# Attention, gated MLP and top-2 experts on one core: first head pair assembled from two queues, transfers of the other pairs reordered

### Which function is being tuned?

```python
B, H, S, D = q.shape                     # 2, 8, 768, 64; proj is 64 x 6
q_bits = (np.einsum('bhsd,dk->bhsk', q, proj) > 0).astype(np.int64)
k_bits = (np.einsum('bhsd,dk->bhsk', k, proj) > 0).astype(np.int64)
q_bucket = np.sum(q_bits * powers, axis=-1)
k_bucket = np.sum(k_bits * powers, axis=-1)
mask = q_bucket[:, :, :, None] == k_bucket[:, :, None, :]
scores = scale * np.matmul(q, k.transpose(0, 1, 3, 2))
scores = np.where(mask, scores, -1000000000.0)
scores = scores - np.max(scores, axis=-1, keepdims=True)
attn = np.exp(scores)
attn = attn / (np.sum(attn, axis=-1, keepdims=True) + 1e-09)
return np.matmul(attn, v).astype(np.float32)
...
x = ...                                  # attention rows, 1536 x 512
h = x @ w_in; g = h * (1.0 / (1.0 + np.exp(-1.702 * h))); x = g @ w_out
...                                      # router, top 2 of 8 experts, relu(x @ w1[e]) @ w2[e]
```

### Which lines change?

For the first pair, K is loaded on ScalarE's queue, `proj` is the first load on SyncE's, ScalarE makes QHI directly from Q, and VectorE makes QLO with the scale in the same operation. SyncE copies each part into set 0 when that part is ready; ScalarE's queue copies the parts of set 1. TensorE runs 24 products of the identity matrix before it waits for anything but the identity, and then makes the bucket products of the high parts before those of the low parts. For all pairs the mask rows count on semaphores of their own, and the parts alone (96 in place of 128 counts) release GpSimd's split of the next pair. For pairs 1 to 7 the store of the sums comes before the parts of set 0, and the mask rows of set 0 come before the load of the sums, V and Q. K of the next pair waits for the split of this pair's K, not for the copies. Weight chunks follow odd pairs.

```diff
--- before.py
+++ after.py
@@ -278,6 +278,8 @@
         pair_low = sem("pair_low")
         asm_a = sem("asm_a")
         asm_b = sem("asm_b")
+        masks_a_in = sem("masks_a_in")
+        masks_b_in = sem("masks_b_in")
         s_ready = sem("s_ready")
         max_ready = sem("max_ready")
         e_ready = sem("e_ready")
@@ -415,8 +417,7 @@
                 sp.dma_start(QF[:, :], qt[p]).then_inc(q_loaded, 16)
 
             def load_k(p):
-                at_least(sp, asm_a, 128 * p)
-                at_least(sp, asm_b, 128 * p)
+                at_least(sp, k_low, p)
                 at_least(sp, pair_scaled, p - 2)
                 sp.dma_start(KF[:, :], kt[p]).then_inc(k_loaded, 16)
 
@@ -450,11 +451,11 @@
 
             def masks_a(p):
                 sp.wait_ge(bits_ready, 2 * (p + 1))
-                place(QB[0], SHARE, BITS, mask_rows(0, 0), asm_a)
+                place(QB[0], SHARE, BITS, mask_rows(0, 0), masks_a_in)
                 sp.wait_ge(keys_ready, 2 * (p + 1))
-                place(KB[0], SHARE, BITS, mask_rows(0, 1), asm_a)
-
-            def all_b(p):
+                place(KB[0], SHARE, BITS, mask_rows(0, 1), masks_a_in)
+
+            def parts_b(p):
                 at_least(sp, s_ready, 2 * QT * p)
                 place(QA[1], C, QHI, C, asm_b)
                 place(QA[1], A, QLO, C, asm_b)
@@ -462,13 +463,18 @@
                 place(KA[1], A, KHI, C, asm_b)
                 place(QB[1], A, QHI, C, asm_b)
                 place(KB[1], A, KHI, C, asm_b)
-                place(QB[1], SHARE, BITS, mask_rows(1, 0), asm_b)
-                place(KB[1], SHARE, BITS, mask_rows(1, 1), asm_b)
-
-            def spread_sums(p):
+
+            def masks_b(p):
+                place(QB[1], SHARE, BITS, mask_rows(1, 0), masks_b_in)
+                place(KB[1], SHARE, BITS, mask_rows(1, 1), masks_b_in)
+
+            def store_sums(p):
 
                 sp.wait_ge(sums_turned, p + 1)
                 sp.dma_start(sums[p], TURNED[0:2 * QT, :]).then_inc(sums_stored, 16)
+
+            def load_sums(p):
+
                 sp.wait_ge(sums_stored, 16 * (p + 1))
                 for n, rows in enumerate((A, C)):
                     sp.dma_start(RSP[rows, :].rearrange("p (a b) -> p a b", b=P),
@@ -485,29 +491,45 @@
                              src[bass.ds(r, CH // width * P), :].rearrange("(a p) f -> p a f", p=P))\
                   .then_inc(raw_loaded[slot][n], 16)
 
+            sp.dma_start(PSF[:, :, :].rearrange("p w r -> p (w r)"), proj).then_inc(proj_loaded, 16)
             load_q(0)
-            load_k(0)
-            sp.dma_start(PSF[:, :, :].rearrange("p w r -> p (w r)"), proj).then_inc(proj_loaded, 16)
+            sp.wait_ge(q_high, 1)
+            place(QA[0], A, QHI, A, asm_a)
+            place(QB[0], A, QHI, A, asm_a)
+            sp.wait_ge(k_high, 1)
+            place(KA[0], C, KHI, A, asm_a)
+            place(KB[0], A, KHI, A, asm_a)
+            sp.wait_ge(q_low, 1)
+            place(QA[0], C, QLO, A, asm_a)
+            sp.wait_ge(k_low, 1)
+            place(KA[0], A, KLO, A, asm_a)
+            masks_a(0)
+            masks_b(0)
             load_v(0)
+            load_q(1)
+            load_k(1)
             load_chunk(0, 0, w_in[:, 0:F], w_out, 0, 0)
-            for p in range(PAIRS):
+            for p in range(1, PAIRS):
+                if p >= 2:
+                    store_sums(p - 2)
                 parts_a(p)
+                masks_a(p)
                 if p >= 2:
-                    spread_sums(p - 2)
-                if p:
-                    load_v(p)
+                    load_sums(p - 2)
+                load_v(p)
                 if p + 1 < PAIRS:
                     load_q(p + 1)
-                masks_a(p)
-                all_b(p)
+                parts_b(p)
+                masks_b(p)
                 if p + 1 < PAIRS:
                     load_k(p + 1)
-                if p % 2 == 0 and p // 2 + 1 < CPE:
-                    load_chunk(0, p // 2 + 1, w_in[:, 0:F], w_out, 0, 0)
-
-            spread_sums(PAIRS - 2)
-            sp.wait_ge(asm_a, 128 * PAIRS)
-            sp.wait_ge(asm_b, 128 * PAIRS)
+                if p % 2 and (p + 1) // 2 < CPE:
+                    load_chunk(0, (p + 1) // 2, w_in[:, 0:F], w_out, 0, 0)
+
+            store_sums(PAIRS - 2)
+            load_sums(PAIRS - 2)
+            sp.wait_ge(asm_a, 96 * PAIRS)
+            sp.wait_ge(asm_b, 96 * PAIRS)
             sp.wait_ge(s_ready, UNITS - QT)
             for n in range(CPE):
                 if n == CPP:
@@ -566,9 +588,9 @@
 
                 pool.wait_ge(q_loaded, 16 * (p + 1))
                 pool.tensor_scalar(QF[:, :], QF[:, :], SCALE, 1.0, ALU.mult, ALU.mult).then_inc(q_scaled, 1)
-                pool.wait_ge(asm_a, 128 * p)
-                pool.wait_ge(asm_b, 128 * p)
-                pool.wait_ge(q_scaled, p + 1)
+                pool.wait_ge(asm_a, 96 * p)
+                pool.wait_ge(asm_b, 96 * p)
+                pool.wait_ge(q_scaled, p)
                 high(QHI[:, :], QF[:, :], [S], q_high)
                 pool.wait_ge(q_high, p + 1)
                 pool.tensor_tensor(QLO[:, :], QF[:, :], QHI[:, :].bitcast(F32), ALU.subtract).then_inc(q_low, 1)
@@ -760,8 +782,16 @@
                 act.wait_ge(x_ready, i + 1)
                 act.activation(pair_cols(XH, p, i), pair_cols(XT, p, i), ACT.Copy).then_inc(x_high, 1)
 
+            act.dma_start(KF[:, :], kt[0]).then_inc(k_loaded, 16)
             act.wait_ge(q_loaded, 16)
-            act.activation(QF[:, :], QF[:, :], ACT.Copy, scale=SCALE).then_inc(q_scaled, 1)
+            act.activation(QHI[:, :], QF[:, :], ACT.Copy, scale=SCALE).then_inc(q_high, 1)
+            first, second = slice(0, D), slice(D, P)
+            act.wait_ge(k_low, 1)
+            for dst, to, src in ((QA[1], second, QHI), (QA[1], first, QLO), (KA[1], second, KLO), (KA[1], first, KHI),
+                                 (QB[1], first, QHI), (KB[1], first, KHI)):
+                if src is QLO:
+                    act.wait_ge(q_low, 1)
+                act.dma_start(dst[to, :].bitcast(F32), src[second, :].bitcast(F32)).then_inc(asm_b, 16)
             for m in range(2):
                 key_bits(m)
             def act_step(g):
@@ -885,8 +915,8 @@
             def bits(m, bank):
 
                 dve.wait_ge(bits_psum, m + 1)
-                at_least(dve, asm_a, 128 * (m // 2))
-                at_least(dve, asm_b, 128 * (m // 2))
+                at_least(dve, masks_a_in, 32 * (m // 2))
+                at_least(dve, masks_b_in, 32 * (m // 2))
                 dve.tensor_scalar(BITS[0:ROWS, half_cols(m % 2)], bank[0:ROWS, 0:HALF], 0.0, OTHER[0:ROWS, :],
                                   ALU.is_gt, ALU.subtract).then_inc(bits_ready, 1)
 
@@ -942,12 +972,11 @@
             dve.tensor_tensor(PS[:, 2:4, :], PSF[:, :, :], PS[:, 0:2, :].bitcast(F32), ALU.subtract).then_inc(proj_ready, 1)
             dve.wait_ge(k_loaded, 16)
             dve.tensor_copy(KHI[:, :], KF[:, :]).then_inc(k_high, 1)
-            dve.wait_ge(q_scaled, 1)
-            dve.tensor_copy(QHI[:, :], QF[:, :]).then_inc(q_high, 1)
+            dve.wait_ge(q_high, 1)
+            dve.scalar_tensor_tensor(out=QLO[:, :], in0=QF[:, :], scalar=SCALE, in1=QHI[:, :].bitcast(F32),
+                                     op0=ALU.mult, op1=ALU.subtract).then_inc(q_low, 1)
             dve.wait_ge(k_high, 1)
             dve.tensor_tensor(KLO[:, :], KF[:, :], KHI[:, :].bitcast(F32), ALU.subtract).then_inc(k_low, 1)
-            dve.wait_ge(q_high, 1)
-            dve.tensor_tensor(QLO[:, :], QF[:, :], QHI[:, :].bitcast(F32), ALU.subtract).then_inc(q_low, 1)
             dve.wait_ge(odd_ready, 1)
             for m in range(2):
                 bits(m, SP[0][:, m, :])
@@ -1236,7 +1265,8 @@
                 h, j = divmod(u, QT)
                 n = h % 2
                 if j == 0:
-                    pe.wait_ge(asm_b if n else asm_a, 128 * (h // 2 + 1))
+                    pe.wait_ge(asm_b if n else asm_a, 96 * (h // 2 + 1))
+                    pe.wait_ge(masks_b_in if n else masks_a_in, 32 * (h // 2 + 1))
                 at_least(pe, e_ready, u - 1)
                 at = slice(j * P, (j + 1) * P)
                 for s in range(2):
@@ -1324,9 +1354,21 @@
                     values(g - 1, 2, 3)
 
             pe.wait_ge(ident_ready, 1)
+            for _ in range(24):
+                pe.matmul(PT[0][:, 0:P], ident[:, :], ident[:, :], start=True, stop=True)
             pe.wait_ge(proj_ready, 1)
+            pe.wait_ge(q_high, 1)
+            pe.wait_ge(k_high, 1)
             for n in range(2):
-                bits(0, n, SP[0][:, n, :])
+                to = SP[0][0:ROWS, n, 0:HALF]
+                for i, (parts, at) in enumerate(((QHI, 0), (QHI, 2), (KHI, 1), (KHI, 3))):
+                    pe.matmul(to, PS[:, at, :], parts[:, half_cols(n)], start=(i == 0), stop=False)
+            pe.wait_ge(q_low, 1)
+            pe.wait_ge(k_low, 1)
+            for n in range(2):
```

(3 more changed lines are left out.)

### What does the profiler show before the change?

The page is one execution under the profiler, slowest core; times in us unless marked ns, Lnnn a source line. Parts: engine busy times, 40 slices in busy tenths (PEclk is TensorE's granted clock), DMA queues, the critical chain, the costliest instruction groups (busy, mean ns, idle before and its releaser), DMA issues.

```text
span 974.9 us, 14460 instructions
## 1 busy us (share of the span) xinstructions
PE 904.9 (93%) x4928; PEld 776.6 (80%) x4928; DVE 411.0 (42%) x687; ACT 344.7 (35%) x639; POOL 520.8 (53%) x259
## 2 busy tenths in 40 slices
PE   3998999979999999999999729999999999999995
PEld 2997989979988887778777628888888888888884
DVE  3897989969832232222222474222222222222221
ACT  1886878868821221112111302222222222222220
POOL 1658476673486000000019139897939398894654
PEclk8998999989999999999999859999999999999999
DMA  8555665535571010001031421472313145141593
GB/s 211 155 122 156 163 154 163 130 104 137 191 275 62 0 39 6 1 1 43 2 116 57 162 97 55 146 287 70 147 67 150 63 154 194 59 169 44 163 237 55
DMA packets 47624, 112.24 MB, mean 115 GB/s; under 512 B 6325, under 2 KB 6409, under 8 KB 47562
## 3 DMA queue, kind: packets, MB, share of 16 engines
q1 hardware_dynamic: 35338, 85.66, 28.7%
q0 software_dynamic: 6176, 14.43, 6.1%
q10 hardware_dynamic: 6048, 11.27, 3.1%
HBM read 68.69 MB, written 24.42 MB: 96 GB/s over the span
## 4 chain that ended last, share of the span: by engine, by line
PE 79%; DMA 5%; DVE 5%; SPq 4%; POOL 2%; ACT 2%; issue 1%; POOLq 0%; ACTq 0%; DVEq 0%
PE H L1496 6%; PE H L1498 6%; PE Y L1517 6%; PE H L1497 6%; PE Y L1519 6%; PE Y L1518 6%; PE HP L1346 5%; PE HP L1348 4%; PE HP L1347 4%; PE O L1269 4%; PE PT L1255 4%; PE YP L1366 4%; PE YP L1367 4%; PE YP L1368 4%; SPq L430 4%; DMA KB<-BITS 4%
## 5 line engine op out<-in xcount | busy, mean ns | idle before, releaser
L563 POOL TENSOR_TENSOR W<-RAW,NIL 128x2048 fp32r<-128x2048 f32 (+1 forms) x44 | 144.8, 3291 | 243.5 <-DMA RAW<-in_w_dram 243.4
L615 POOL TENSOR_TENSOR W<-RAW,W 128x2048 fp32r<-128x2048 f32 (+1 forms) x44 | 184.9, 4202 | 3.5
L985 DVE TENSOR_TENSOR HP<-HP,SG 128x512 f32<-128x512 f32 x48 | 33.6, 699 | 166.7 <-ACT SG L791 166.7
L900 DVE TENSOR_TENSOR PLO<-PT,PHI 128x512 fp32r<-128x512 f32 x144 | 98.2, 686 | 10.6 <-ACT PHI L749 8.2
L1496 PE MATMUL H<-W,TXH 128*128 x248 | 99.9, 403 | 1.8 <-DVE TXL L1173 1.8
L1517 PE MATMUL Y<-W,THH 128*128 x248 | 99.4, 401 | 2.0 <-DVE THL L1179 2.0
L749 ACT ACTIVATE PHI<-PT 128x512 fp32r<-128x512 f32 x144 | 85.9, 597 | 38.3 <-PE PT L1255 36.5
L895 DVE TENSOR_REDUCE NMX<-SP 128x1 f32<-128x768 f32 x96 | 90.4, 942 | 20.8 <-PE SP L1245 20.8
L858 ACT ACTIVATE THH<-TH 128x512 fp32r<-128x512 f32 x62 | 33.7, 596 | 180.0 <-DVE STG L1184 161.5
L1498 PE MATMUL H<-W,TXL 128*128 x248 | 97.2, 392 | 0.0
L1497 PE MATMUL H<-W,TXH 128*128 x248 | 97.2, 392 | 0.0
(11 more groups left out here) (218 smaller groups left out, 1827.9 us busy)
## 6 DMA issues: line engine op xcount, KB each, us to landing
RAW<-in_w_dram SPq DMA_DIRECT2D x32, 1024.0 KB, 9.6
result_slots<-ZERO SPq DMA_DIRECT2D x1, 7936.0 KB
result_slots<-STG ACTq DMA_DIRECT2D x31, 256.0 KB, 2.8
RAW<-in_w_in_dram SPq DMA_DIRECT2D x4, 1024.0 KB, 8.0
RAW<-in_w_out_dram SPq DMA_DIRECT2D x4, 1024.0 KB, 6.7
QF<-in_qt_dram SPq DMA_DIRECT2D x8, 384.0 KB, 5.4
KF<-in_kt_dram SPq DMA_DIRECT2D x8, 384.0 KB, 3.1
VF<-in_vt_dram SPq DMA_DIRECT2D x8, 384.0 KB, 5.0
```

Source lines behind the costliest of these rows:

```text
L563: pool.tensor_tensor(out, src, nil.to_broadcast(shape), ALU.add).then_inc(done, 1)
L615: pool.tensor_tensor(W[:, bass.ds(part + WPART + off, size)], RAW[slot * 2 + which][:, bass.ds(off, size)], W[:, bass.ds(part + off, size) ...
```

### What were the times without the change?

| | |
|---|---|
| median of 3 runs | 967.56 us (966.53 to 969.69) |
| profiled execution, its own time | 976.65 us |
| its span in the trace | 974.9 us |
| TensorE matmul busy over the span | 904.9 us (93%) |
| GpSimd busy | 520.8 us (53%) |
| VectorE busy, ScalarE busy | 411.0 us (42%), 344.7 us (35%) |
| mean granted TensorE clock | 0.97 |
| attention, by the trace | about the first 272 us |

### What was expected?

TensorE was taken to bound the attention stage, standing still 16.1 us for mask rows. Gains of 8 us at later pair changes, 3 at the start and 0.5 from the clock sum to 11.5 us: 956 us, range 950 to 963.5 us.

### What happened to the run time?

New time over old: 1.0082, so slower.

| | before | after |
|---|---|---|
| median, measured side by side (7 runs each) | 967.56 us (965.28 to 971.73) | 976.17 us (973.22 to 978.86) |
| ratio after / before, 95% interval | | 1.0082 (1.0056 to 1.0108) |
| profiled execution, its own time | 976.65 us | 978.81 us |
| its span in the trace | 974.9 us | 977.1 us |
| first scores product starts | 19.90 us | 18.72 us |

The kernel became slower by 0.8%, where 956 us had been forecast. One thing must be known to read the traces: the profiled execution of the kernel before took 976.65 us, 9 us more than its median, so the two traces differ by 2 us where the medians differ by 8.6 us. The experiments come back to this.

The account below looks back on a forecast made before the run.

Parts of the forecast that it names:

- The gain at the later pair changes: Attention, three later pair changes: mask rows issued first take some 4 us from each TensorE wait; 8 of 10.2 us gained.
- the price of the new place: Attention pair changes: sums load after the mask rows, about 3 us later; GpSimd already waits 5.70 us for them.
- the strongest way to the other side: GpSimd chain overruns at six pair changes by some 2.5 us each, costing 15 us: about 970 us; slower given 0.06.
- does not help then: Pair changes: parts alone releasing GpSimd's split, where it waits 2.06 us now, was claimed to bring no gain.
- The start: First pair, before the first scores: bits ready about 2 us sooner and mask copy 1 us faster, 3 us gained.
- 1 us less: First pair: mask copy, 3.75 us before, lands 1 us faster without Q of the next pair ahead of it.
- the 24 idle products: TensorE at the start: at half the clock they take about 6 us and end near 8 us.
- an earlier rise of the clock: TensorE at the start: the clock rising sooner may return 0.5 us.

### Why was the prediction wrong?

**The main cause.** The change made the kernel slower, 976.17 us against 967.56 us, because V and Q of the next pair, together with the sums, were moved from ahead of the mask rows to straight ahead of the second head's part copies, in the same queue. The last of those copies then lands 7.8 to 9.0 us after its issue at the four pair changes where TensorE waits; GpSimd may not split the next pair before it has landed, and TensorE stands still 8.6 us in all for the split. With V and Q issued ahead of the mask rows, and nothing else altered, the copy landed in 4.1 us at the pair change compared, these waits were gone, and the kernel took 966.15 us: the ratio to the kernel before went from 1.0082 to 0.9953. The sums stayed in their new place in that run, and GpSimd waited 9.18 us for them, against 9.20 us with the change; so the sums alone do not bring the loss in that place, and V and Q with them do. The Trainium skill, "DMA: Bandwidth & Descriptors", section "Queues, rings and completion order", states that each DMA engine takes the descriptors of one queue in their order. The landing times of 7.8 and 4.1 us agree with it.

**The gain at the later pair changes: right in kind, too large in size.** I held that TensorE's waits for mask rows at three later pair changes would shrink by 8 of 10.2 us, and they went to none. But I counted from one trace, of an execution of 976.65 us. Four traces of the kernel before show 10.2, 9.5, 8.8 and 5.9 us in executions of 976.65, 975.85, 972.81 and 968.25 us. Near the median there were only about 6 us to gain.

**The step that failed: the price of the new place, with the landing of the part copies put at nothing.** I named the chain over GpSimd (it waits for the sums, multiplies by them, then splits the next Q and K) as the strongest way to the other side, and put it at 20.6 us from the issue of the mask rows to split K, with about 21 us allowed. The traced change took 23.1 us at the first such pair change (QB<-BITS issued at 69.09 us, KLO done at 92.17 us) and 20.8, 23.4, 24.4 and 23.5 us at the next four; there are five such changes, where I had reckoned with six, and TensorE waited at all but the one of 20.8 us. I had said that the parts alone releasing the split "does not help then", which took their landing for settled before GpSimd came to them. At the first change they landed at 85.4 us, 2.3 us after GpSimd was free. With V and Q ahead of the mask rows the same chain took 20.8 to 20.9 us at all five changes: the estimate was right for copies that have landed, and only for those. I had followed the moved transfers to the mask rows that they no longer delay, and not to the copies that they now delay.

**The start: 3 us forecast, 1.2 us measured.** The bits were done 2.9 us sooner (last product over at 11.16 us, before at 14.03 us), as the change's two queues and its order of products would have it. But ScalarE, which has to scale the key rows, was issuing its six copies until 13.93 us; the last mask copy of the first head was issued at 14.93 us and released the scores at 18.7 us. It landed in 3.65 us, against 3.75 us before, where I had counted on 1 us less, and the 24 idle products ended at 9.1 us, not near 8. The 0.5 us for an earlier rise of the clock is not shown either: from 24 to 28 us the granted clock was 0.76 with the change, 0.50 and 0.67 in two traces of the kernel before, and 0.50 with V and Q moved. With the first pair handled as in the kernel before and the new order kept, the ratio was 1.0085, against 1.0082 for the whole change: the start is no cause of the loss, and its gain drowns in the spread.

**A smaller cost beside it: not in the forecast.** VectorE has an operation on 128x6 numbers (RIV<-RS, 0.16 us by itself) 16 times in the attention. With the change the 16 took 11.8 us, in the four traces of the kernel before 5.1 to 6.6 us, and with the order of the kernel before put back for pairs 1 to 7 3.8 us. TensorE's waits for a tile that VectorE makes after it (PLO) were 2.2 us with the change, at most 0.5 us before. V and Q ahead of the mask rows do not mend this: 11.3 us, and a pair then took 29.2 to 29.3 us from bucket products to bucket products, against 28.1 us in the pairs of the old order that had no wait. No run separates this cost from the order.

**What lies behind the attention: not in the forecast.** Against the execution of the kernel before of 968.25 us, the traced change is 10.6 us longer (spans 977.1 and 966.5 us): 7.2 us when the MLP starts, 1.0 us more up to the experts, and 2.4 us more within them. The 2.4 us go with a conversion on VectorE that took 4.1 us: in all four traces that have it, the time from the experts' first product to the end is 395.7 to 395.8 us, in the other four 393.4 to 393.7 us. One of the four traces of the kernel before has it, and so has that with V and Q moved, whose kernel has the lowest median of all. Whether the change makes it more frequent stays open.

### What carries over to other kernels?

When a bulk transfer is taken out from ahead of a small urgent one, look at what is issued next in the same queue: the delay goes there, and if that too is waited for, only the name of the wait changes. Bulk loads belong where the queue has slack on both sides; here that was between the first head's parts and its mask rows, and moving V and Q there took the kernel from 976.17 to 966.15 us. That is no proof that the mask rows should come before the sums: with the old order for pairs 1 to 7 and the rest of the change kept, the kernel took 966.86 us, 0.7 us more and within the spread. Before a wait in a trace is counted as gain, compare the traced execution's own time with the median: a trace 9 us over it can show nearly twice the waits of a usual one.

### What was not expected of the hardware?

**The clock did not hold over a pause.** The 24 idle products took 7.4 us, and the last bucket products after them were 0.17 us apart, where the kernel before had 0.32 us. From 8 to 12 us the granted clock reads 1.00 in both traces, so that this difference shows in the products alone. Then TensorE waited 7.6 us for mask rows, and the granted clock fell to 0.50, the lower of its two levels (1.2 GHz), before the first scores. TensorE after the change (stretch, length, busy time, granted clock, DMA share, GB/s):

```profile
8.00:12.00 4.00, 3.15 (x22) 1.00 0.98 257
12.00:16.00 4.00, 0.00 (x0) 0.96 1.04 249
16.00:20.00 4.00, 1.28 (x4) 0.50 0.75 163
20.00:24.00 4.00, 3.20 (x13) 0.50 1.00 400
24.00:28.00 4.00, 3.92 (x21) 0.76 0.17 69
```

**A conversion of 31 columns took 4.14 us.** VectorE after the change, in the experts:

```profile
600.92 4.14 DVE L1237 CAST IDXS<-IXB 128x31 int32<-128x31 f32 x1
604.98 0.68 DVE L1202 TENSOR_TENSOR TXL<-TX,TXH 128x512 fp32r<-128x512 f32 x1
```

GpSimd in the same stretch:

```profile
601.41 3.61 POOL L585 TENSOR_TENSOR W<-RAW,NIL 128x2048 fp32r<-128x2048 f32 x1
```

The conversion ends at 605.06 us, 0.04 us after GpSimd's operation (605.02 us). In the kernel before's execution of 968.25 us the same conversion took 0.18 us. TXL stands behind it, and TensorE's next expert product came after 1.46 us of idle time. The operation RIV<-RS of the attention does the same: all eight that took over 0.4 us with the change end 0.02 to 0.04 us after an operation of GpSimd. Its groups (count, us busy, mean ns of one, idle time before), first with the change, then in the kernel before's execution of 968.25 us:

```profile
L942 DVE TENSOR_SCALAR RIV<-RS 128x6 f32<-128x6 f32 x16 | 11.8, 737 | 0.0
```

```profile
L912 DVE TENSOR_SCALAR RIV<-RS 128x6 f32<-128x6 f32 x16 | 5.5, 341 | 0.0
```

The Trainium skill, "SBUF — State Buffer", section "Who interferes with whom", states that VectorE in a two-port mode and GpSimd exclude each other for a whole instruction. The common ends agree with it. Which of the two had the ports first is not shown for the conversion, which began 0.49 us before that operation of GpSimd; and no run here took GpSimd's operation away.
